# VectorE takes over the normalisation of probabilities and V's sums in the tiles

**Trace summary.** How to read it: one execution, slowest core, us unless ns; L and a number is a source line. 1 busy time by engine, 2 the same in 40 slices (tenths; PEclk the granted TensorE clock), 3 DMA queues, 4 the chain that set the end, 5 groups by cost and what they waited for, 6 DMA issues and landing times.

```text
span 907.8 us, 17669 instructions
## 1 busy us (share of the span) xinstructions
PE 873.0 (96%) x6621; PEld 585.7 (65%) x6621; DVE 504.5 (56%) x1215; ACT 469.0 (52%) x1299; POOL 104.2 (11%) x139
## 2 busy tenths in 40 slices
PE   6888799999999999999999999999999999999998
PEld 4566577877778777777788865455464554554553
DVE  5887677384585774854734747155174173371540
ACT  4787557567565564653744655164173261451540
POOL 5202323013041023320210000000000000000000
PEclk9999999999999999999999999999999999999999
DMA  9803321614302224010000400000000000000000
GB/s 262 299 24 100 98 96 31 212 52 123 120 28 76 60 69 126 27 29 15 1 2 1 186 1 1 24 13 1 35 0 12 23 0 22 13 0 23 13 1 35
DMA packets 26534, 51.09 MB, mean 56 GB/s; under 512 B 1952, under 2 KB 9312, under 8 KB 26464
## 3 DMA queue, kind: packets, MB, share of 16 engines
q1 hardware_dynamic: 26464, 50.16, 17.4%
HBM read 45.43 MB, written 4.72 MB: 55 GB/s over the span
## 4 chain that ended last, share of the span: by engine, by line
PE 84%; DVE 8%; ACT 4%; issue 2%; POOL 1%; DMA 0%; SPq 0%; DVEq 0%; ACTq 0%; POOLq 0%
PE psum L850 36%; PE psum L953 21%; PE psum L901 19%; PE psum L319 2%; PE psum L272 2%; PE psum L292 2%; DVE g_words L887 1%; PE psum L265 1%; ACT prob L384 1%; DVE region L676 1%; PE psum L311 1%; POOL prob L406 1%; DVE g_words L334 1%; DVE gs L877 1%; DVE stat L397 1%
## 5 line engine op out<-in xcount | busy, mean ns | idle before, releaser
L850 PE MATMUL psum<-xs_words,region 128*128 128x288 f16 (+1 forms) x2688 | 388.7, 303 | 10.7 <-DVE gs L877 9.7
L850 PEld LDWEIGHTS psum<-xs_words,region 128*128 128x128 f16 x2688 | 258.1, 98 | 130.9 <-DVE gs L877 12.4
L901 PE MATMUL psum<-g_words,region 128*128 128x288 f16 x1536 | 202.4, 287 | 1.4 <-DVE region L676 1.4
L953 PE MATMUL psum<-region,g_words 128*128 128x512 f16 x864 | 188.3, 379 | 0.0
L901 PEld LDWEIGHTS psum<-g_words,region 128*128 128x128 f16 x1536 | 147.7, 98 | 39.7 <-DVE region L676 1.6
L953 PEld LDWEIGHTS psum<-region,g_words 128*128 128x128 f16 x864 | 84.6, 98 | 100.1
L934 DVE TENSOR_SCALAR region<-region 128x384 f32<-128x384 f32 x96 | 34.5, 360 | 136.9 <-ACT region L925 136.9
L406 POOL TENSOR_TENSOR prob<-prob,stat 96x408 f32<-96x408 f32 (+1 forms) x80 | 65.6, 820 | 327.5 <-DVE stat L399 327.5
L925 ACT ACTIVATE region<-psum,x_scl 128x384 f32<-128x384 f32 x96 | 55.8, 581 | 62.1 <-PE psum L850 62.1
L384 ACT ACTIVATE prob<-g_words,stat 96x102 f32<-96x102 f32 x192 | 70.1, 371 | 5.8 <-DVE stat L361 5.8
L962 ACT ACTIVATE region<-psum,x_scl 128x512 f32<-128x512 f32 x18 | 12.3, 682 | 111.0 <-PE psum L953 111.0
(11 more groups left out here) (83 smaller groups left out, 738.3 us busy)
## 6 DMA issues: line engine op xcount, KB each, us to landing
x_all<-in_w_out SPq DMA_DIRECT2D x16, 512.0 KB, 8.1
x_all<-in_w_in SPq DMA_DIRECT2D x16, 512.0 KB, 5.8
region<-in_w_out SPq DMA_DIRECT2D x10, 512.0 KB, 7.6
region<-in_v_win SPq DMA_DIRECT2D x16, 306.0 KB
region<-in_k_t SPq DMA_DIRECT2D x8, 582.0 KB, 4.4
region<-in_q_t SPq DMA_DIRECT2D x16, 288.0 KB, 3.5
out<-region SPq DMA_DIRECT2D x18, 256.0 KB, 2.0
region<-in_w_in SPq DMA_DIRECT2D x8, 512.0 KB, 16.7
```

Of the source, the lines that this page charges most:

```text
L850: mm = pe.matmul(dst, w[:, a, f // FG, c, P * (f % FG):P * (f % FG) + P], xs[:, b, c, :], start=(c == 0 and (a, b) == (0, 0)), stop=(c == ...
L901: mm = pe.matmul(dst, w_out1_parts[:, a, d, f, :], g1[:, b, f, :], start=(f == 0 and (a, b) == (0, 0)), stop=(f == FC - 1 and (a, b) == PA ...
L953: mm = pe.matmul(dst, g2[:, b, f, P * o:P * o + P], w_out2_parts[:, a, f, :], start=(f == 0 and (a, b) == (0, 0)), stop=(f == FC - 1 and ( ...
```

**Old kernel.**

| what | us |
|---|---|
| median of 3 runs | 911.95 (911.76 to 912.35) |
| the profiled execution's own time | 909.59 |
| its span in the profile | 907.8 |
| TensorE busy with matmuls | 873.0 (96%) |
| VectorE busy | 504.5 (56%) |
| ScalarE busy | 469.0 (52%) |
| GpSimd busy | 104.2 (11%) |

**Computes.**

```python
q_d, k_d, v_d = (a.reshape(B, H, Sd, 4, D).mean(axis=3) for a in (q, k, v))
out_d = sm_attn(q_d, k_d, v_d)                       # softmax over 144 pooled keys
out_up = np.repeat(out_d, 4, axis=2)
scores = np.where(abs(pos[:, None] - pos[None, :]) < 4, scale * q @ k.T, -1e9)
out_local = softmax(scores) @ v                      # a = exp / (sum + 1e-9)
x = (out_up + out_local) as (2304, 512)
h = x @ w_in1;  x = (h * sigmoid(h)) @ w_out1        # first layer
h = x @ w_in2;  out = elu(h) @ w_out2                # second layer
```

**Modification.** VectorE normalises the probabilities in the tiles, as the next instruction behind the reciprocal. V's sums in the tiles go to VectorE as one reduction for a pair of heads, in place of three additions on GpSimd; three of four are made in the tile ahead (places 24, 27 and 30 of tile 0, places 17, 23 and 28 of the later even tiles), the fourth at place 12 of the odd tile. The second pooling of Q and K moves from place 4 to place 8. The loads of V's rows are issued one tile earlier. GpSimd keeps its work in the prologue.

```diff
-        def pool_norm(pool, base, s, first):
+        def normalise(engine, base, s, first):
...
-        def pool_v(pool, base, r, j, first):
...
-            if not first:
-                pool.wait_ge(valued, STEPS * (u - 2) + DSTEPS)
-            pool.tensor_tensor(v_pool[0:SPH, par, j], rows[0], rows[2], ALU.add).then_inc(v_pooled, 1)
...
+        def dve_v(dve, base, r, j):
+
+            u = base + r
+            dve.wait_ge(vraw_in[2 * r + j], 32 * (u >> 2) + 32)
+            dve.wait_ge(valued, STEPS * (u - 2) + DSTEPS)
+            dve.tensor_reduce(v_pool[0:SPH, r, j], v_raw[0:SPH].rearrange("p k f d -> p k d f"), AX.X,
+                              ALU.add).then_inc(v_pooled, 1)
...
-        STEADY = planned(STEADY_BURSTS, (1, 2), [0, 4], by_pair(STEADY_BURSTS, (1, 2)))
+        STEADY = planned(STEADY_BURSTS, (1, 2), [0, 8], by_pair(STEADY_BURSTS, (1, 2)))
...
+        V_AHEAD, V_LAST = ([24, 27, 30], [17, 23, 28]), [12]
+
+        def dve_v_at(dve, t, hf, place):
+            ahead = V_AHEAD[t > 0]
+            if hf and t < NT1 - 2 and place in ahead:
+                n = ahead.index(place)
+                dve_v(dve, 2 * t + 4, n // 2, n % 2)
+            if not hf and place in V_LAST:
+                n = PAIRS - len(V_LAST) + V_LAST.index(place)
+                dve_v(dve, 2 * t + 2, n // 2, n % 2)
+
         def dve_attention(dve, t, hf, place):
             base, plan = 2 * t + 2, plan_of(t)
+            dve_v_at(dve, t, hf, place)
             for r in steps_at(plan.pool, place):
                 dve_pool(dve, base, r, False, hf)
...
             for s in steps_at(plan.recip, place):
                 dve_recip(dve, base, s, False)
+                normalise(dve, base, s, False)
...
-                if t % 2 == 1:
-                    load_rows(u - 2, 0, 1)
-                    load_windows(u - 1, 1, 0)
-                    load_rows(u - 1, 1, 0)
-                    load_rows(u - 1, 1, 1)
                 load_qk(u, 0, hf, False)
                 if hf == 0:
                     load_rows(u, 0, 0)
                 load_windows(u, 0, hf)
+                if hf == 0:
+                    load_rows(u, 0, 1)
...
                 load_qk(u + 1, 1, hf, False)
-                if hf:
-                    load_windows(u + 1, 1, hf)
+                if hf == 0:
+                    load_rows(u + 1, 1, 0)
+                load_windows(u + 1, 1, hf)
+                if hf == 0:
+                    load_rows(u + 1, 1, 1)
...
-            for t in range(NT1 - 1):
-                base = 2 * t + 2
-                for s in range(SEG):
-                    if s % 2 == 0 and s < PAIRS and t % 2 == 1:
-                        for j in range(2):
-                            pool_v(pool, base, s // 2, j, False)
-                    pool_norm(pool, base, s, False)
```

More of the change, by code:

```diff
@@ L399, in dve_recip @@
             dve.reciprocal(inv, total).then_inc(recipd, 1)
-        def pool_norm(pool, base, s, first):
+        def normalise(engine, base, s, first):
             u, par, i = unit_of(base, s)
             rows, n, w = (SPH, 2, SP) if i < DSTEPS else (QB, 4, KW)
-            pool.wait_ge(recipd, STEPS * u + i + 1)
+            engine.wait_ge(recipd, STEPS * u + i + 1)
             own = prob[0:rows, s % 2, 0:n * w].rearrange("p (n w) -> p n w", n=n)
-            pool.tensor_tensor(own, own,
+            engine.tensor_tensor(own, own,
                                stat[0:rows, s % 2, 3, 0:n].unsqueeze(2).broadcast_to([rows, n, w]),
@@ L444, in dve_values, with pool_v @@
             last.then_inc(o_used, 1)
-        def pool_v(pool, base, r, j, first):
[L448 to L452, removed]
+        def pool_v(pool, r, j):
+            pair = 2 * r + j
+            rows = [v_raw_first[pair][0:SPH, :, f, :] for f in range(FACTOR)]
+            pool.wait_ge(vraw_in[pair], 32)
             pool.tensor_tensor(rows[0], rows[0], rows[1], ALU.add).then_inc(v_halved, 1)
@@ L455, in pool_v @@
             pool.wait_ge(v_halved, 2 * pair + 2)
-            if not first:
-                pool.wait_ge(valued, STEPS * (u - 2) + DSTEPS)
-            pool.tensor_tensor(v_pool[0:SPH, par, j], rows[0], rows[2], ALU.add).then_inc(v_pooled, 1)
+            pool.tensor_tensor(v_pool[0:SPH, r, j], rows[0], rows[2], ALU.add).then_inc(v_pooled, 1)
+        def dve_v(dve, base, r, j):
[4 more added lines that the diff above has]
+                              ALU.add).then_inc(v_pooled, 1)
         def pe_keep_warm(pe, n):
@@ L500, in slot_pool @@
             if 0 <= k - 1 < SEG:
-                pool_norm(pool, 0, k - 1, True)
+                normalise(pool, 0, k - 1, True)
             if k in V_SLOT:
-                pool_v(pool, 0, V_SLOT.index(k) // 2, V_SLOT.index(k) % 2, True)
+                pool_v(pool, V_SLOT.index(k) // 2, V_SLOT.index(k) % 2)
         Plan = namedtuple("Plan", "scores turn values stats recip take pool exp evict")
@@ L537, in pe_attention @@
                 pe_scores(pe, base, s, False, hf)
+        V_AHEAD, V_LAST = ([24, 27, 30], [17, 23, 28]), [12]
[7 more added lines that the diff above has]
+                dve_v(dve, 2 * t + 2, n // 2, n % 2)
         def dve_attention(dve, t, hf, place):
             base, plan = 2 * t + 2, plan_of(t)
+            dve_v_at(dve, t, hf, place)
             for r in steps_at(plan.pool, place):
                 dve_pool(dve, base, r, False, hf)
+            if t < NT1 - 2:
+                for r in steps_at(STEADY.pool, place - 2 * FC):
+                    dve_pool(dve, base + 2, r, False, 1 - hf)
             for s in steps_at(plan.recip, place):
                 dve_recip(dve, base, s, False)
+                normalise(dve, base, s, False)
             for s in steps_at(plan.stats, place):
```

**Outcome.** Run time went up by 0.65%.

The changed kernel took 916.81 us (median of 6 runs, 914.37 to 919.61), the kernel before 911.01 us beside it (6 runs, 909.40 to 912.35): a ratio of 1.0065, 95% interval 1.0043 to 1.0087. It is slower by 0.65%; 907 us, and faster, was predicted. The profiled execution of the changed kernel took 915.65 us, its span is 913.9 us, 6.1 us longer than the span before.

What follows compares the result with a forecast made beforehand. TensorE was taken to bound the kernel, busy for 873 of 907.8 us. From 911.95 us, 2.2 us for tile 0 and 3 us for the odd tiles were taken off, giving 906.8; predicted 907 us, range 903 to 911.5 us.

Steps and rivals of the forecast that it cites:

- 2.2 us won in tile 0: Tile 0: normalisations on VectorE save 2.6 us at its end and some 0.8 us earlier, V's reduction costs some 1.2 us.
- 1 us in each of three odd tiles: Odd tiles: without GpSimd slowing VectorE and with K's second pooling at place 8, about 1 us less, three times: -3 us.
- where nobody waits for the gate: Steady tiles: three of V's four reductions over two tiles lie in output halves, where no wait for the gate occurs.
- Even tiles have slack: 0: Even tiles: VectorE's added work there was to change the time by 0.
- The size of the reduction: V's reduction at place 24, ahead of a reciprocal: some 1.2 us, from 1.34 us for 1152 columns.
- The win of the normalisation itself: Tile 0: two normalisations at its end fall from 1.82 and 1.83 to 0.55 us each, saving 2.6 us; earlier ones 0.8 us.
- The rival named in the prediction: VectorE, fuller by 35 us, delays gates at places 8 and 12 of odd tiles 1.5 us each: about 916 us; slower 0.10.

**Why the prediction was wrong.**

The prediction was 907 us: 2.2 us won in tile 0 and 1 us in each of three odd tiles, with no cost in the even tiles. The kernel takes 916.81 us. By the profiled executions it lost 6.1 us where 5.2 us were to be won. Of these 11.3 us, 7.3 lie in tiles 2 and 4 and the slow clock behind tile 4, and 3.4 in tile 0.

**The main cause.** V's sums for a pair of heads are one reduction on VectorE, and in tiles 2 and 4 the third of them stands at place 28 (the places are 0 to 31), near the end of the tile's output half, between the last attention output for the next tile and the maximum over that tile's tokens. TensorE stands still until it has that maximum. Its waits there were 2.42 and 3.74 us, and 6.4 us for the maximum in all, instead of 0.9 us; the slow clock behind the longer one cost 1.67 us more. With that one reduction moved into the following tile, and VectorE as busy as before the move, the kernel took 907.92 us, which is 8.9 us less and 0.3% under the kernel before.

**The step that failed** was that V's reductions in the output halves cost nothing, "where nobody waits for the gate" (what VectorE writes for TensorE's next hidden block), and with it the term "Even tiles have slack: 0". It was true of the gate, but the gate was the only wait of TensorE that was priced there. The output half ends in another one: the last output, the maximum, its spread over all partitions by TensorE, the split of the tokens. In place of 0, tiles 2 and 4 lost 2.58 and 3.07 us. In the kernel before TensorE already waited 0.67 us for that maximum in tile 4, so there was no slack there to put 1.9 us into.

**The wait for the load was not priced.** The three reductions ahead share one buffer, so each load starts when the reduction before it ends. In tile 4 the rows took 4.61 us to land, and VectorE waited 1.65 us for them; in tile 2, where four weight loads of 512 KB had been issued just ahead, it waited 1.45 us. With the third load left out the two waits of TensorE for the maximum fell to 0.90 and 2.03 us and the time to 912.31 us.

**The size of the reduction was off.** It was estimated at 1.2 us from K's reduction, 1152 columns in 1.34 us. It takes 1.93 us for 1024 columns: 1.88 ns a column instead of 1.17. K's reduction reads neighbouring words, V's reads words that lie 512 bytes apart. The Trainium skill, page "SBUF — State Buffer", section "Door 1: The DMA port swizzle", says that an access which crosses to a new line of 16 bytes pays a penalty; these two rows agree in direction, but they also differ in partitions (72 and 128) and in length, and don't isolate the stride.

**Tile 0 did not win 2.2 us; it lost 1.24 us.** The two normalisations at its end did fall, from 1.82 and 1.83 us to 0.59 and 0.58 us. The chain of waits of the kernel after shows what stands ahead of them now (start us, us, what):

```profile
98.74 1.82 DVE region L461
100.57 0.09 DVE stat L397
...
100.89 0.59 DVE prob L406
...
108.08 1.82 DVE region L461
109.90 0.09 DVE stat L397
...
110.22 0.58 DVE prob L406
...
113.25 1.84 DVE region L461
```

Each of the two reciprocals (L397 and what follows) waits for a reduction of V (L461) of 1.82 us on the chain. One of the two had been counted, at 1.2 us; the other, ahead of the last reciprocal, had not. The third, at 113.25 us, stands ahead of the last part of the maximum, as in tiles 2 and 4, but TensorE waited only 0.55 us for it here. The win of the normalisation itself was over-sized as well: with it alone on VectorE, TensorE's idle time in tile 0 fell by 1.8 us, from 13.03 to 11.20 us, where some 3.4 us were forecast, because the weight split behind it came later and TensorE's wait for that grew from 1.4 to 3.8 us. With V's reductions in the tile the idle time was 13.91 us. These are single executions, and the clock moves the tile's length by as much.

**The odd tiles were right.** About 1 us was expected of each; tiles 1 and 3 won 0.93 and 0.98 us, and tile 5 won 0.97 us where the clock did not fall (in the kernel with the reduction moved). TensorE's wait for the gate fell from 2.1 to 1.1 us in each of the three. With the normalisation alone on VectorE it was 1.5 to 1.8 us, with V's sums alone (and the second pooling at its new place) 0.7 us; what of that is the pooling's place was not tried. VectorE is busier and still no later: without GpSimd beside it, the lower half of the gate took 450 ns in the mean instead of 539 ns in the 112 of the tiles behind tile 0, and the longest took 459 ns instead of 1014 ns. The Trainium skill, "SBUF — State Buffer", section "Who interferes with whom", has GpSimd share one of VectorE's two pairs of ports under an exclusive lock, so that of two instructions that need it the later one blocks. The trace of the kernel before agrees: a VectorE addition to 96x4 numbers began at 260.79 us and lasted 1.51 us, until 262.30 us, and GpSimd's two instructions of that time filled 260.62 to 262.27 us.

**The rival named in the prediction**, a fuller VectorE that delays the gates of the odd tiles while tile 0 wins nothing, gave 916 us. That is close to what was measured by luck: tile 0 indeed won nothing, but the delay of the gates, which was to cost 4.5 us, did not happen, and the waits for the gate fell from 9.7 to 6.5 us. And the 37 us of normalisation, moved alone, made the kernel faster: 908.73 us against 910.69 us of the kernel before.

**What to carry to other kernels.**

Before work is put on an engine that has idle time, list all the waits of the bounding engine that end on it, not only the one that the change is about: here the idle output half of VectorE ended in the maximum that TensorE needs. The length of each tile, taken between two events that occur once a tile, finds such a place at once. A load into a single buffer that is issued when its predecessor is consumed needs its whole latency as a gap in the plan; a consumer in an in-order queue holds up all that stands behind it.

**What the runs showed of the hardware.**

The clock of TensorE fell in the middle of the kernel after a wait of only some microseconds. Behind the waits for the maximum at the end of tile 4, of 3.74 us in the changed kernel, 3.16 us with V's sums alone and 2.03 us with the third load left out, the 4 us from the end of the wait had a mean granted clock of 0.57, 0.62 and 0.63, and in the first case 36 matmuls took 6.08 us instead of 4.41. Behind a wait of 1.72 us at the same place, with the third sum moved, it stayed at 1.00, but behind one of 2.42 us, at the end of tile 2 of the changed kernel, too (1.00 from 236 to 248 us), so the wait's length alone does not decide it. What does was not tried.
